# Attention and two MLPs in split float32: the moving operands of the main matmuls read from the last column to the first

**Trace summary.** One profiled execution on the slowest core, in us unless ns is written; L12 is line 12 of the kernel. 1 busy time (PEld: TensorE's weight loads), 2 busy tenths in 40 slices (PEclk: granted clock), 3 DMA queues, 4 the chain that ended last, 5 costly groups with the idle time before them and its releaser, 6 DMA issues.

```text
span 2088.2 us, 26112 instructions
## 1 busy us (share of the span) xinstructions
PE 2068.0 (99%) x9276; PEld 1725.2 (83%) x9276; DVE 1599.6 (77%) x2441; ACT 1194.6 (57%) x2059; POOL 1.7 (0%) x8
## 2 busy tenths in 40 slices
PE   9999999999999999999999999999999999999998
PEld 7778888888888888888888788888888888888887
DVE  5798888877778777777778877777777777777765
ACT  4666666555565555555556655555555555555554
POOL 0000000000000000000000000000000000000000
PEclk9999999999999999999999999999999999999999
DMA  9402021210202101011102011011011010110111
GB/s 323 110 19 71 31 71 51 58 30 11 56 25 41 31 11 41 24 17 30 42 9 90 21 41 41 1 41 38 3 41 31 9 41 4 38 41 1 40 21 20
DMA packets 223987, 86.90 MB, mean 42 GB/s; under 512 B 193488, under 2 KB 212944, under 8 KB 221296
## 3 DMA queue, kind: packets, MB, share of 16 engines
q1 hardware_dynamic: 219888, 84.73, 15.7%
q10 hardware_dynamic: 3968, 0.49, 0.2%
HBM read 60.29 MB, written 24.90 MB: 41 GB/s over the span
## 4 chain that ended last, share of the span: by engine, by line
PE 94%; DVE 4%; issue 1%; ACT 1%; DMA 0%; DVEq 0%; SPq 0%; ACTq 0%
PE bank L404 16%; PE bank L406 16%; PE bank L405 16%; PE bank L395 14%; PE bank L397 14%; PE bank L396 14%; PE bank L587 2%; PE bank L558 1%; DVE gl L883 1%; DVE g_sb L910 1%; DVE wsl L883 0%; PE bank L501 0%; PE bank L499 0%; PE bank L497 0%; PE bank L521 0%
## 5 line engine op out<-in xcount | busy, mean ns | idle before, releaser
L404 PE MATMUL bank<-gh,oh 128*128 128x512 f32 (+1 forms) x1536 | 595.6, 388 | 5.1 <-DVE ol L883 4.5
L406 PE MATMUL bank<-gh,ol 128*128 128x512 f32 (+1 forms) x1536 | 595.3, 388 | 0.0
L405 PE MATMUL bank<-gl,oh 128*128 128x512 f32 (+1 forms) x1536 | 595.2, 388 | 0.0
L395 PE MATMUL bank<-xh,wsh 128*128 128x512 f32 (+1 forms) x1344 | 525.6, 391 | 1.6 <-DVE wsl L883 1.0
L396 PE MATMUL bank<-xl,wsh 128*128 128x512 f32 (+1 forms) x1344 | 520.9, 388 | 0.0
L397 PE MATMUL bank<-xh,wsl 128*128 128x512 f32 (+1 forms) x1344 | 520.7, 387 | 0.0
L883 DVE TENSOR_TENSOR gl<-g_sb,gh 128x512 fp32r<-128x512 f32 (+1 forms) x768 | 491.4, 678 | 3.4 <-ACT gh L643 3.3
L643 ACT ACTIVATE gh<-g_sb 128x512 fp32r<-128x512 f32 (+1 forms) x768 | 460.2, 620 | 14.6 <-DVE g_sb L910 14.6
L643 ACT ACTIVATE p_sb<-bank 128x512 f32<-128x512 f32 (+1 forms) x384 | 227.9, 594 | 335.5 <-PE bank L397 335.3
L910 DVE SCALAR_TENSOR_TENSOR g_sb<-g_sb 128x512 f32<-128x512 f32 (+1 forms) x576 | 395.3, 686 | 19.6
L404 PEld LDWEIGHTS bank<-gh,oh 128*128 128x128 f32 x1536 | 288.4, 188 | 65.4 <-issue 7.5
(11 more groups left out here) (98 smaller groups left out, 916.3 us busy)
## 6 DMA issues: line engine op xcount, KB each, us to landing
y_mid<-xf SPq DMA_DIRECT2D x10, 1024.0 KB, 4.8
xf<-y_mid SPq DMA_DIRECT2D x10, 1024.0 KB, 5.4
out<-xf SPq DMA_DIRECT2D x160, 64.0 KB, 2.1
v_sb<-in_v SPq DMA_DIRECT2D x72, 128.0 KB, 3.2
qk<-in_q SPq DMA_DIRECT2D x12, 512.0 KB, 4.6
qk<-in_k SPq DMA_DIRECT2D x12, 512.0 KB, 5.6
w_raw<-in_moe_w_in SPq DMA_DIRECT2D x32, 128.0 KB, 3.9
o_raw<-in_moe_w_out SPq DMA_DIRECT2D x16, 256.0 KB, 3.7
```

The source lines that it names most:

```text
L395: nc.tensor.matmul(ps[:, 0:n], wsh[:, c, cols], ah, start=first, stop=False, skip_group_check=not first)
L404: nc.tensor.matmul(ps, oh[:, half, c, cols], gh[:, g, 0:n], start=first, stop=False)
L405: nc.tensor.matmul(ps, oh[:, half, c, cols], gl[:, g, 0:n], start=False, stop=False)
L406: return nc.tensor.matmul(ps, ol[:, half, c, cols], gh[:, g, 0:n], start=False, stop=last)
```

**Starting point.**

| | before |
|---|---|
| time, median of 3 runs | 2089.32 us |
| lowest and highest | 2088.83 and 2090.36 us |
| span of the profiled execution | 2088.2 us |
| TensorE matmul busy | 2068.0 us (99%), 9276 instructions |
| TensorE weight load busy | 1725.2 us (83%) |
| VectorE busy | 1599.6 us (77%) |
| ScalarE busy | 1194.6 us (57%) |
| mean granted TensorE clock | 0.999 |

**Task.**

```python
B, N, C, F = 2, 6080, 256, 2048
qn = q / (norm(q, axis=1) + 1e-6);  kn = k / (norm(k, axis=1) + 1e-6)   # norms over the N rows
s = kn.transpose(0, 2, 1) @ qn / tau          # 256 x 256 for each of the 2 batches
a = softmax(s, axis=-1)
x = (v @ a).reshape(B * N, C)                 # 12160 tokens
for w_in, w_out in (layer 1, layer 2):
    h = maximum(x @ w_in, 0)
    x = (h * h) @ w_out
return x                                      # 12160 x 256, float32
```

**Change tried.** The views of the moving operands run from column n - 1 to column 0, with a step of -1, in the two helpers that issue all matmuls of the MLP layers. The output views and the stationary operands are as they were. The up products therefore stand in PSUM, and then in `gh` and `gl`, with their columns mirrored, and the down projection mirrors them back. The float32 matmuls of the attention part, its float32r products and the transposes are not touched.

```diff
@@ product (up projection)
-                ah, al = xh[u % 2][:, m, 0:n], xl[u % 2][:, m, 0:n]
+                ah, al = xh[u % 2][:, m, n - 1::-1], xl[u % 2][:, m, n - 1::-1]
@@ down (down projection)
-                nc.tensor.matmul(ps, oh[:, half, c, cols], gh[:, g, 0:n], start=first, stop=False)
-                nc.tensor.matmul(ps, oh[:, half, c, cols], gl[:, g, 0:n], start=False, stop=False)
-                return nc.tensor.matmul(ps, ol[:, half, c, cols], gh[:, g, 0:n], start=False, stop=last)
+                nc.tensor.matmul(ps, oh[:, half, c, cols], gh[:, g, n - 1::-1], start=first, stop=False)
+                nc.tensor.matmul(ps, oh[:, half, c, cols], gl[:, g, n - 1::-1], start=False, stop=False)
+                return nc.tensor.matmul(ps, ol[:, half, c, cols], gh[:, g, n - 1::-1], start=False, stop=last)
```

**Estimate beforehand.** The prediction took TensorE, busy for 99% of the span, as the bound. With backward reading at one column a cycle, 2089.3 + 0 gave a forecast of 2089 us, with a range from 2085 to 2140 us.

**Outcome.** New time over old: 1.0238, so slower.

| | before | after |
|---|---|---|
| time, median | 2089.47 us | 2138.47 us |
| ratio after / before | | 1.0238, 95% interval 1.0225 to 1.0251 |
| span of the profiled execution | 2088.2 us | 2136.2 us |
| TensorE matmul busy | 2068.0 us (99%) | 2117.5 us (99%) |
| VectorE and ScalarE busy | 1599.6 and 1194.6 us | 1600.3 and 1192.3 us |

A forecast was written before the change was run, and what follows sets the result against it.

The forecast's parts named there:

- milder rival: Start of each changed matmul: a few ns more, 9 us for each ns, 2,098 to 2,150 us; slower overall had 0.34.
- the case taken as likeliest: Changed matmuls: backward reading also feeds one column a cycle, adding 0 to 2089.3 us; within 0.2% had 0.62.
- What bounds the kernel: Whole kernel: TensorE is the bound, busy 99% of the span; the six changed matmul lines make about 90% of the chain.
- What the change leaves alone: All engines: no instruction, column or wait added or removed; ScalarE and VectorE do what they did.
- One column in each cycle, backward too: Changed matmuls: about 0.42 ns for one column at 2.4 GHz, backward likely as forward.
- The halved rate: 8640 changed matmuls: two cycles a column, about 0.21 us more each, near 3,910 us; slower overall had 0.34.
- the fixed part of the pace: Matmul pace: about 13 ns; a gain would need it to shrink, which no row hints at; faster had 0.04.

**Why the prediction was wrong.**

The forecast was 2089 us, no difference, with a chance of 0.34 for slower and a range up to 2140. The kernel took 2138.47 us, 49.0 us more. The range holds this only because it was stretched for a milder rival; the case taken as likeliest didn't come.

**What bounds the kernel: right.** The forecast said that TensorE is the bound, with 94% of the chain of waits, so that any change of a matmul's pace reaches the end. It did: the times between starts of the 512- and 480-column matmuls grew by 47.1 and 4.9 us, shorter pauses and the rest gave back 4.5, and the span of the profiled execution grew by 48.0 us.

**What the change leaves alone: right.** Neither instructions nor their order, nor the work of ScalarE and VectorE (1192 and 1600 us busy, as before), nor the granted clock changed.

**One column in each cycle, backward too: right from 448 to 512 columns.** With the other engines idle, backward matmuls take 206.7 ns at 448 columns, 220.0 at 480 and 233.3 at 512, which is 0.417 ns for a column more, a column in each cycle at 2.4 GHz. The halved rate, some 3,910 us, which the forecast named as the strongest way to the other side, didn't come.

**The failing step: "if the backward walk feeds one column a cycle as well, the sum is 2089.3 + 0".** It took the fixed part of the pace, about 13 ns over the 213.3 ns that 512 columns need, as independent of the order of reading, and argued from the count of words: the same words, all used. But that part is what changed, from 13.3 to 20.0 ns. In the kernel the 512-column matmuls lost 6.5 ns each and the 480-column ones 3.3, a mean of 6.0, less what shorter pauses gave back. The forecast had priced a few ns for each matmul as a milder form, "9 us for each ns", and gave it too small a chance; the size fits. Its picture, a cost at the start of each matmul, isn't shown: such a cost would be the same at every width, but with the other engines idle backward cost 6.7 ns at 512 columns, 3.0 at 480, 4.3 at 384, 0.1 at 320 and -1.5 at 256.

**The main cause.** A float32r matmul of 512 columns whose moving operand falls from one small group of columns (32 or fewer) to the next is paced at 233.3 ns and not at 226.7, and the changed kernel is a nearly unbroken row of 8640 such matmuls of 512 or 480 columns. Runs separate this from its rivals:

- It isn't contention with the other engines: 60 matmuls of 512 columns with all other engines idle took 13.60 us forward and 14.00 backward.
- It isn't the negative step or the 2-dimensional view: with all main matmuls reading groups of four columns in order but falling inside each group, the kernel took 2089.64 us; with the groups falling and each rising inside, 2138.72 us.
- It isn't that the walk starts at the far end, nor its direction at large: with all else idle, groups of 64 or 128 columns from last to first had 226.7 and 227.0 ns, groups of 32 or fewer 233.2 to 233.5. Why the step lies between 32 and 64 columns is open.
- It isn't a property of backward reads alone. With the moving operand forward and only the weights taken from every second column, the kernel took 2133.94 us, and its 512-column matmuls were 233.2 ns apart. So the 226.7 ns of before hold for rising reads together with plain weights, and changing either one loses them. Doing both costs no more than one: backward with such weights had 233.5 ns alone.
- It depends on what came before. With the up projection alone backward the kernel took 2123.75 us, 34 us more where the share of its matmuls gives 23; the rest is two slower forward matmuls after each switch (238.4 and 231.6 ns, where 226.8 is usual) and some 3 ns at each switch to backward.

That both patterns set the pace is shown. That the moving read and the weight load beside it get in each other's way is argued and not shown: with 96 weight columns in place of 128 a load was shorter (161 ns and not 188) and yet the forward matmul slower (230.0 ns), so a longer load isn't the reason, but no run has a float32r matmul without its weight load. Which part of the memory or of the array is behind it stays open.

The Trainium skill, page "TensorE: Matmul & The Clock Gate", section "Back-to-back issue gap", says that in a real kernel the spacing of matmuls is set by the weight load and the matmul together. The runs agree in kind, since the weights' pattern alone moved the pace from 226.7 to 233.2 ns. The same section gives N / 2.4 + 2.5 ns for a single one, an estimate of 215.8 ns for 512 columns; bfloat16 had 215.8 to 216.0 in both directions, float32r 226.7 at best.

The Trainium skill, page "SBUF — State Buffer", section "Door 1: The DMA port swizzle (why `[64,N]` ≈ `[32,N]`)", says that memory lines are 16 bytes and that several reads in a row of one line run at full bandwidth. That would make the full backward walk free, with four words to a line. The kernel with words falling inside groups of four agrees (2089.64 us); the kernel with the groups themselves falling does not (2138.72 us), so a count of reads to a line doesn't give the pace here.

**What to carry to other kernels.**

In a kernel bound by back-to-back matmuls, the few ns over the column count are a term of their own: a mean of 6.0 ns on 8640 matmuls is 52 us, 2.5% of this kernel, and both operands' patterns set it. "The same words, all used" says nothing of it, so a changed access pattern is measured at the kernel's own type, width and weight pattern. 60 matmuls alone were enough here: they gave 226.7 and 233.3 ns, the kernels 226.9 and 233.4. If a mirrored or permuted order is wanted with float32r matmuls of 512 columns, blocks of 64 columns or more, or words inside groups of four, were turned at no cost here. Directions that change from one matmul to the next had 236.7 ns, more than all backward.

**What the runs showed of the hardware that was not expected.**

All of these are matmuls alone, with the other engines idle; the numbers are ns from start to start.

- With 128 plain weights, backward float32r matmuls have a constant 20.0 ns over the column count (columns / 2.4 GHz) at 448, 480 and 512 columns (206.7, 220.0 and 233.4 ns), 17.7 at 384, 13.4 at 320 and 11.8 at 256. Forward ones have 13.3 at 512, 320 and 256, but 17.1 at 480 and 16.0 at 448.
- Taking every second column of 512 costs as much as taking them all: 256 such columns took 230.0 ns forward and 233.3 backward, where 256 neighbouring ones took 120.0 and 118.5. A column in each cycle holds for neighbouring columns only.
- A forward float32r matmul of 512 columns that starts one column (4 bytes) further on took some 237 ns, and one whose weights start one column further on 232.3.
- Fewer weight columns made a forward matmul of 512 columns slower: 230.0 ns with 96 and 230.5 with 72, against 226.7 with 128.
- For bfloat16 with 128 or with 96 weight columns, and for plain float32 of 256 columns, the direction made no difference that these runs show (215.8 to 216.0 ns in all).
